# A three-layer fp32 kernel on one core: load order, the first tiles' preparation and the last tile's way out, rearranged

## The edit

It touches four things. SyncE's queue: the raw weights of pairs 5 to 7 are loaded ahead of sub-tile 1; sub-tiles 2 and 3 move ahead of loads that they followed; the loads of the first raw weights wait until the first tile's f and then x have landed; `load_sums(7)` moves behind a store. The preparation of stage 2: its units are spread anew (scan of sub-tile 1 in unit 8 instead of 11, of sub-tile 2 in 12 instead of 14; the operands' splits in 14 instead of 15), and the weight sums of pairs 6 and 7 are split in units 16 and 17, the last ones in slot `extra`. The start of TensorE's program: another order of the first transposes, and 16 and 10 `ident` transposes. The end: VectorE turns the last stage's banks straight out of PSUM, and each bank is stored as soon as it is turned, half from SyncE's queue and half from ScalarE's.

```diff
+SUMS_SLOT = (0, 1, 0, 1, 0, 1, 1, 1)
-W2_FIRST, W2_STEP = 2, 3
+W2_FIRST, W2_STEP = 3, 3
-COLD1, COLD2 = 12, 24
+COLD1, COLD2 = 16, 10
...
+        def store_last(eng, i, quarters):
+            stage = STAGES - 1
+            n, w = size(stage), width(stage)
+            d, h = banks(stage)[i]
+            at = (STARTS[stage] + h * w) // BLK
+            eng.wait_ge(s_turned, tiles_before(stage) - tiles_before(STAGES1) + i + 1)
+            for q in quarters:
+                eng.dma_start(
+                    out_blocks[d, q, :, at:at + w // BLK, :],
+                    turned[BLK * q:BLK * (q + 1), d * n + h * w:d * n + (h + 1) * w].rearrange("r (b j) -> r b j", j=BLK),
+                ).then_inc(s_out_last, 16)
...
+                    sp.wait_ge(s_ws, max(b for b in range(pair) if SUMS_SLOT[b] == slot) + 1)
...
-            sp.dma_start(rows[:, :], lower_bound.rearrange("(k p) -> k p", p=P)).then_inc(s_rows, 16)
             load_first(sp, f_logit, stage_f, s_f0)
-            for pair in range(RAW):
-                load_raw(pair)
-            sp.wait_ge(s_f0_t, KH)
-            sp.wait_ge(s_x0_t, 1)
-            load_sub(0)
-            load_raw(3)
-            load_raw(4)
-            load_next_sub(1)
-            for pair in range(5, PAIRS):
-                load_raw(pair)
+            sp.dma_start(rows[:, :], lower_bound.rearrange("(k p) -> k p", p=P)).then_inc(s_rows, 16)
+            sp.wait_ge(s_f0, 32)
+            load_raw(0)
+            sp.wait_ge(s_x0, 32)
+            load_raw(1)
+            load_raw(2)
+            sp.wait_ge(s_f0_t, KH)
+            sp.wait_ge(s_x0_t, KH)
+            load_sub(0)
+            for pair in range(RAW, PAIRS):
+                load_raw(pair)
+            load_next_sub(1)
             load_sums(1)
             load_sums(0)
+            load_next_sub(2)
             store_middle(0)
             load_sums(2)
-            load_next_sub(2)
             load_sums(3)
             load_sums(4)
+            load_next_sub(3)
             load_sums(5)
-            load_next_sub(3)
             load_sums(6)
-            load_sums(7)
             for stage in range(2, STAGES1 - 1):
                 store_middle(stage - 1)
+                if stage == 2:
+                    load_sums(7)
                 load_next_sub(sub_of(stage + 1, 1))
...
-            store_out(STAGES - 1)
+            for i in range(4):
+                store_last(sp, i, (0, 1))
...
+            pool.wait_ge(s_state, KH)                 # GpSimd, ahead of the down weights' low parts
...
-                if s == 1 and j == 7:                 # ScalarE, units of stages 0 and 1
-                    weight_sums_high(PAIRS - 2)
+                if u == 14:
                     for i in range(len(SINGLES)):
                         single_high(2, i)
...
-                if u == PLAIN:                        # ScalarE, from unit 16 on
-                    weight_sums_high(PAIRS - 1)
...
                 keep_product(u, BANK_A, KEEP_U2, 4)
+                if u in (PLAIN, PLAIN + 1):
+                    weight_sums_high(6 + u - PLAIN)
...
+            for i in range(4):                        # ScalarE, at the end
+                store_last(act, i, (2, 3))
...
-                if j == 3 or (s == 1 and j == 6):     # VectorE, units of stages 0 and 1
-                    scan(s + 1, h if j == 3 else 1)
-                if s == 1 and j == 3:
-                    transpose_f(sub_of(2, 1))
+                if u == 3:
+                    scan(1, 0)
+                if u == 8:
+                    scan(2, 0)
+                if u == 9:
+                    sum_early(2)
+                if u == 12:
+                    scan(2, 1)
...
+                if u in (0, 5, 9):
+                    transpose_f((0, 5, 9).index(u))
...
+                if u == 14:
+                    for i in (0, 1):
+                        single_low(2, i)
+                if u == 15:
+                    for i in (2, 3, 4):
                         single_low(2, i)
...
+                if stage < STAGES - 1:                # VectorE, turn
+                    dve.wait_ge(s_taken, tiles_before(stage) + i + 1)
+                    src = sent[:, 2 * d + h, 0:w]
+                else:
+                    dve.wait_ge(s_down, chunk_end(last_unit(stage), 1) - len(banks(stage)) + i + 1)
+                    src = S[:, 2 * d + h, 0:w]
...
+            pe.wait_ge(s_f0, 32)                      # TensorE, at the start
+            transpose_first(stage_f, 0, 0, s_f0_t)
             pe.wait_ge(s_rows, 16)
             nc.tensor.transpose(U[:, BANK_C, 0:KH], rows[:, :], ident[0:KH, 0:KH]).then_inc(s_bound_t, 1)
-            transpose_first(stage_f, 0, s_f0, s_f0_t, True)
-            transpose_first(stage_x, 2, s_x0, s_x0_t, False)
+            pe.wait_ge(s_x0, 32)
+            transpose_first(stage_x, 2, 0, s_x0_t)
+            transpose_first(stage_f, 0, 1, s_f0_t)
+            transpose_first(stage_x, 2, 1, s_x0_t)
```

More of the change, by code:

```diff
@@ L121, in build @@
         raw = [keep.rearrange("p a n -> p (a n)"), sent.rearrange("p a n -> p (a n)"), extra[:, 6 * SUB:9 * SUB]]
-        sums_raw = [raw[0], raw[2]]
+        sums_raw = [(raw[0], raw[2])[slot] for slot in SUMS_SLOT]
         next_raw = extra[:, 6 * SUB:6 * SUB + 8 * P]
@@ L288, in load_sums @@
             def load_sums(pair):
+                slot = SUMS_SLOT[pair]
                 if pair < 2:
@@ L408, in _ @@
             for pair in range(PAIRS):
-                pool.wait_ge(s_raw_sums[pair % 2], 16 * (pair // 2 + 1))
-                sums(lambda i: sums_raw[pair % 2][:, i * P:(i + 1) * P], s_wsums, 4 * pair)
+                slot = SUMS_SLOT[pair]
+                pool.wait_ge(s_raw_sums[slot], 16 * SUMS_SLOT[:pair + 1].count(slot))
+                sums(lambda i: sums_raw[pair][:, i * P:(i + 1) * P], s_wsums, 4 * pair)
             def pace(pair, step):
```

93 lines of the change are left out of this document (43 added, 50 removed).

## What the kernel has to compute

```python
sig = 1 / (1 + exp(-f_logit))                      # x, f_logit: 6080 tokens x 256
f = lower_bound + (1 - lower_bound) * sig
h = f[:, t] * h + (1 - f[:, t]) * x[:, t]          # a scan over the tokens, y[:, t] = h
g1 = leaky(y @ w_in);   z = g1 @ w_out             # 256 -> 2048 -> 256, slope 0.01
g2 = bend(z @ w2_in);   out = g2 @ w2_out          # 256 -> 2048 -> 256, (h+1)^2/4 between -1 and 1
```

## Baseline

| | us |
|---|---|
| three runs, median (lowest to highest) | 1055.88 (1053.82 to 1056.85) |
| the profiled execution, its own time | 1056.29 |
| its span | 1054.2 |
| TensorE busy in it | 1011.8 (96%) |
| VectorE, ScalarE, GpSimd busy | 798.9, 680.5, 201.9 |
| mean granted TensorE clock | 0.989 |

### One profiled run, no edit

How to read it: one execution, slowest core, us unless ns; L and a number is a source line. 1 busy time by engine, 2 the same in 40 slices (tenths; PEclk the granted TensorE clock), 3 DMA queues, 4 the chain that set the end, 5 groups by cost and what they waited for, 6 DMA issues and landing times.

```text
span 1054.2 us, 11838 instructions
## 1 busy us (share of the span) xinstructions
PE 1011.8 (96%) x4397; PEld 825.0 (78%) x4397; DVE 798.9 (76%) x823; ACT 680.5 (65%) x959; POOL 201.9 (19%) x191
## 2 busy tenths in 40 slices
PE   8898899999999999999989999999999999999996
PEld 7786688888888888888867868877776786887885
DVE  4546777777766866854578898898889889888885
ACT  5565667767777677665755656566565666566653
POOL 2214233443333400030022050022004004000000
PEclk9899899999999999999999999999999999999998
DMA  6515144244254140063430011110210201100112
GB/s 175 120 38 95 46 115 96 81 104 115 79 142 115 55 100 1 1 217 118 164 100 1 1 41 21 21 40 4 37 41 1 41 1 38 28 14 1 21 21 37
DMA packets 160477, 65.45 MB, mean 62 GB/s; under 512 B 142626, under 2 KB 149924, under 8 KB 160420
## 3 DMA queue, kind: packets, MB, share of 16 engines
q1 hardware_dynamic: 156356, 48.51, 19.3%
q0 software_dynamic: 3584, 15.73, 4.0%
q10 hardware_dynamic: 480, 0.46, 0.2%
HBM read 40.70 MB, written 23.99 MB: 61 GB/s over the span
## 4 chain that ended last, share of the span: by engine, by line
PE 72%; DVE 13%; ACT 7%; issue 4%; SPq 2%; DMA 2%; POOL 0%; DVEq 0%; ACTq 0%
PE S L1044 37%; PE U L1028 33%; DVE G L842 3%; DVE H L837 2%; ACT G L571 2%; DVE H L817 2%; ACT keep L536 2%; DVE extra L832 2%; PE U L995 2%; SPq L271 2%; ACT extra L551 2%; DVE H L825 1%; DVE VF L799 1%; DVE extra L852 1%; PE S L979 0%
## 5 line engine op out<-in xcount | busy, mean ns | idle before, releaser
L1044 PE MATMUL S<-G,W_down 128*128 128x512 f32 (+2 forms) x2304 | 571.7, 390 | 11.5 <-DVE G L842 11.5
L1044 PEld LDWEIGHTS S<-G,W_down 128*128 128x128 f32 x2304 | 434.8, 189 | 101.9 <-DVE G L842 12.6
L1028 PE MATMUL U<-VF,W_up 128*128 128x512 f32 (+1 forms) x1848 | 468.6, 393 | 19.4 <-ACT keep L536 8.4
L1028 PEld LDWEIGHTS U<-VF,W_up 128*128 128x128 f32 x1848 | 343.9, 188 | 107.1 <-ACT keep L536 17.0
L842 DVE TENSOR_TENSOR G<-H,G 128x1024 fp32r<-128x1024 f32 (+3 forms) x208 | 245.4, 1180 | 109.9 <-ACT G L571 108.9
L536 ACT ACTIVATE keep<-U 128x512 f32<-128x512 f32 (+1 forms) x352 | 207.6, 590 | 186.5 <-PE U L1028 186.2
L571 ACT ACTIVATE G<-H 128x1024 fp32r<-128x1024 f32 (+3 forms) x208 | 200.8, 985 | 8.7 <-DVE H L837 6.2
L551 ACT ACTIVATE extra<-extra,half 128x1024 f32<-128x1024 f32 (+1 forms) x96 | 109.3, 1139 | 117.5 <-DVE extra L832 117.3
L837 DVE SCALAR_TENSOR_TENSOR H<-H,extra 128x1024 f32<-128x1024 f32 (+1 forms) x96 | 124.1, 1302 | 35.0 <-ACT extra L551 35.0
L825 DVE TENSOR_TENSOR H<-U,keep 128x1024 f32<-128x1024 f32 (+1 forms) x88 | 107.2, 1218 | 46.6 <-ACT keep L536 45.5
L817 DVE TENSOR_TENSOR H<-U,keep 128x1024 f32<-128x1024 f32 (+1 forms) x88 | 106.7, 1213 | 30.7 <-PE U L1028 20.4
(11 more groups left out here) (75 smaller groups left out, 348.5 us busy)
## 6 DMA issues: line engine op xcount, KB each, us to landing
ready_up<-G POOLq DMA_DIRECT2D x8, 896.0 KB, 3.9
W_up<-ready_up SPq DMA_DIRECT2D x8, 896.0 KB, 5.1
extra<-in_f_logit_dram SPq DMA_DIRECT2D x44, 128.0 KB, 3.3
extra<-in_x_dram SPq DMA_DIRECT2D x44, 128.0 KB, 3.4
middle<-sent SPq DMA_DIRECT2D x22, 256.0 KB, 2.8
V<-middle SPq DMA_DIRECT2D x5, 1024.0 KB, 5.2
out_dram<-extra SPq DMA_DIRECT2D x40, 128.0 KB, 2.7
ready_down<-G POOLq DMA_DIRECT2D x8, 512.0 KB, 2.9
```

Of the source, the lines that this page charges most:

```text
L1028: mm = nc.tensor.matmul(U[:, bank, 0:w], w_form(j, wp, a), v_form(stage, vp, b), start=fresh and i == 0, stop=i == 2, skip_group_check=True)
L1044: mm = nc.tensor.matmul(S[:, 2 * d + h, 0:w], W_down[:, j, wp, at], g_of(u, e, gp)[:, h * w:(h + 1) * w], start=j == 0 and e == 0 and k == ...
```

## Measured

Faster: a run takes 1.5% less time than it did.

| | before | with the change |
|---|---|---|
| median of four runs each, us (lowest to highest) | 1055.87 (1053.82 to 1056.85) | 1039.22 (1038.13 to 1040.58) |
| the profiled execution, its own time | 1056.29 | 1038.13 |
| its span | 1054.2 | 1036.3 |

The ratio is 0.9845, its 95% interval 0.9825 to 0.9866: 16.6 us saved where 17.1 were forecast. The median is 0.4 us from the 1038.8 of the prediction.

What follows compares the result with a forecast made beforehand. TensorE's three stalls were taken as the bound; 7.1 + 5.8 + 5.7 - 1.3 - 1.4 + 1.2 = 17.1 us saved gave 1038.8. Bounds 1035.1 to 1042.9, widened to 1044.6 for (a) and half a microsecond lower for (b).

Steps and rivals of the forecast that it cites:

- What bounds the kernel: Whole kernel: TensorE works nearly all the span; three long waits in the first 125 us cost 7.1, 5.8 and 6.4 us.
- First stall: Stage 0: raw weights of pair 5, issued behind sub-tile 1, no longer wait for the queue; gain 7.1 us.
- (d): Rival, unit 5: sub-tile 1, behind six weight transfers, holds up `transpose_f`; slower, 1057 us or more; chance 0.02.
- Second stall: Stage 1: sub-tile 2 goes ahead of the store and sums, its work spread; gain 5.8 us.
- (a): Rival: one stall stays because sub-tile 1 or 2, or pair 5's sums, come late; price 5.8, 1044.6 us; chance 0.13.
- Third stall: Start of stage 2: pair 6's split leaves the way of the operands; gain 6.4 less 0.7, 5.7 us.
- Unit 17: Before unit 18: ScalarE waits for sums whose load, `load_sums(7)`, stands behind a store; loss 1.3 us, between 0.5 and 2.1.
- The start: First microseconds: f lands at 5.7, drive at 10.8, fewer idle transposes let TensorE's clock fall; loss 1.4 us, bounds 0 and 2.7.
- The end: Last banks: turned straight out of PSUM, so DMA engines start 1.2 us earlier and stay full; gain 1.2, between 0.5 and 2.0.
- The sum: Whole kernel: all gains less losses give 17.1 us saved, a median of 1038.8 us.
- (c): Rival, stages 0 and 1: removing waits moves nothing since ScalarE and VectorE were themselves too slow; 1056 us; chance 0.02.
- (b): Rival: the start and unit 17 cost nothing and the queue's pair of stores gives more; 1035 to 1036 us; chance 0.08.

Runs made afterwards that it cites:

- the first experiment: Kernel before, with only the raw weights of pairs 5 to 7 moved ahead of sub-tile 1 in SyncE's queue: 1048.11 us, ratio 0.9929.
- the combined kernel: Changed kernel with pair 7's sums ahead of the store, the old queue head without waits, 22 and 24 idle transposes, 12 near the end: 1036.07 us, ratio 0.9825.

## Looking back

### Why the prediction was right, step by step

**What bounds the kernel: right.** Three stalls of TensorE in a kernel that is otherwise its work, each traced to a transfer that came late. Two of these stood behind others in SyncE's queue. The third did not: before `load_sums(6)` went out at 105.53 the queue stood from 104.35 on for the slot, which VectorE's split of an earlier pair had to free; there the change takes the operands out from behind the sums and leaves the load where it is. The experiments that moved only transfers took out the first stall whole and a good third of the second.

**First stall, 7.1: right.** 6.7 by the stretches, where VectorE's wait for sub-tile 0 is in it; 7.1 by the rows of the experiment alone, 7.5 by its median. The margin that was worked out for sub-tile 1 was there: issued from 31.42 to 38.66, and `transpose_f` at 45.82 did not wait. Rival (d) needed it 17 us later than that.

**Second stall, 5.8: right in size (5.9), with a part unstated.** The prediction named the queue as the cause and counted the new spread in the same term, without pricing either alone. The rows divide it: 2.1 from the queue, shown by the experiment, and 3.8 that are ascribed to giving `transpose_x(1)` and `transpose_f(2)` three units instead of two between them. Without the spread rival (a) would have been largely true.

**Third stall, 5.7: 6.3.** The term was under-sized by the 0.7 that was set for the split of T1 and for the sums of pair 5 behind sub-tile 3. Stage 2's first products follow the last `down` directly, at 98.23 behind 96.87. ScalarE's operand splits, which stood behind the split of pair 6 until 112.30 before, are now early:

```profile
92.80 2.70 ACT L552 ACTIVATE VF<-V 128x512 fp32r<-128x512 f32 x5
```

The first two sums of pair 5 did take 0.66 and 0.91 us beside VectorE instead of 0.46 undisturbed, and ScalarE's split went out at 96.55, early enough. The lower bound of that term, nothing, was the right value.

**Unit 17, -1.3: -1.8.** The mechanism was right, and the total from issue to finished sums, taken between 4.6 and 6.2, was 5.9. But the parts were divided wrongly. The landing was carried over from the earlier trace rows as 2.75 us, and was 4.1 behind two stores of 256 KB. The sums, held to be the slow part beside a busy VectorE, took their undisturbed 1.85 us (113.46 to 115.3; 1.84 in the earlier trace rows): GpSimd's first, at 113.46, took 0.47 while VectorE's L838, with one input in PSUM and one in SBUF, ran beside it until 113.95. So with the landing of the earlier trace rows, 1.3 us shorter, the loss would have been about 0.4, an estimate from these rows. The Trainium skill, page "SBUF — State Buffer", section "Who interferes with whom", says that a VectorE instruction with at most one SBUF input, outside its 2-port modes, does not hold GpSimd up; here the trace agrees.

**The start, -1.4: -1.2, by other steps than worked out.** The failed step is the landing of f: "I put its landing at 5.7 (bounds 5.2 and 6.1)", and it was 6.83. The first drive came at 10.35 all the same, not at 10.8, since TensorE turned f faster. These are the weight loads of f's and x's transposes, ns min/median/max, in the changed kernel:

```profile
L1010 PEld LDWEIGHTS S<-ident,extra x16: 135/140/231, 6.8 to 9.8; 128*128 128x128 f32 x12, 64*128 64x128 f32 x4
```

and before:

```profile
L979 PEld LDWEIGHTS S<-ident,extra x16: 179/202/230, 6.1 to 10.4; 128*128 128x128 f32 x12, 64*128 64x128 f32 x4
```

By then TensorE had done nothing but `ident` transposes from 1.53 on, sixteen of them instead of twelve. The Trainium skill, page "TensorE: Matmul & The Clock Gate", section "Part 4: PE-mode transpose", says that transposes don't bring the high level about; here the trace disagrees for the second time after the earlier trace rows, with 140 ns against 231. What was gained there was lost later: 16.30 to 19.4 at 0.50, as predicted in kind ("What moves is TensorE's warmth"), and VectorE's two lows in 2.22 us instead of 1.34, beside GpSimd's subtractions. The 0.2 us set aside for such overlaps had the other sign.

A wait that the prediction left out decides what remains of this. VectorE stood 0.86 us for sub-tile 0's x; before the change it turned that sub-tile at 21.02 without waiting. The sub-tile's eight transfers were issued from 10.82 to 17.78 then and from 10.22 to 18.90 now, with the raw weights, which wait for f and x, just ahead of them. That the weights slow them is argued, not shown; in the five profiles in which the weights don't wait VectorE doesn't either, with the waits it did in four of seven. The first `down` is a poor measure of the start for this reason. In the eight profiles of the changed kernel and its single edits it comes between 18.25 and 21.51, and stage 1 begins between 53.78 and 55.23 without following it: a first `down` at 21.51 went with 54.71, one at 20.45 with 54.86. Against the first experiment, which has the old start and the first stall removed (53.28), the changed kernel begins stage 1 1.6 us late. Start and stage 0 together gained 5.5 us where 5.7 were forecast.

**The end, 1.2: 1.0, and 1.55 by chance.** The stores are bound by the DMA engines, as argued. They begin 1.27 us earlier and give 0.26 back on the way, hence 1.0. The prediction took the low level at the end as given in both kernels; it is not, and the profiled execution of the changed kernel has 1.55 us from that, of which 1.3 are lost again behind the wait of 2.17 us at 524. So the low level was not only "in the first microseconds of stage 0" either, as the prediction wanted.

**The sum.** 17.1 against 16.6 is closer than its terms: they missed by 0.1 to 0.6 us each in both directions, and the stretch from unit 18 to the last `down`, on which the change does next to nothing, took 904.7 to 907.1 us in eleven profiles. That the total came within half a microsecond is in part luck.

**The rivals.** (a), (c) and (d) did not happen in the changed kernel. Of (b) nothing did: the start and unit 17 cost 1.2 and 1.8, and the second queue gave no more. What came out better than forecast is the third stall's full gain, which is no part of (b).

### What to carry to other kernels

Where one queue issues everything, look for the transfer that an engine waits for and then at what stands ahead of it: moving six weight loads past eight input loads gave 7.1 us by the rows, 7.5 by the medians, with no other edit. The earlier place is worth its full price only if the buffer is free by then: ask which instruction frees it and how many units lie between that and the next reader, and move the work as well if they are too few. A small load put behind stores costs their time too (4.1 us to land instead of 2.6), and a wait of TensorE can cost nearly its own length again in the clock behind it (1.55 us behind one of 1.85), so short ones are worth removing too.

### What the runs showed of the hardware

- A wait of 1.85 us before the last 24 products was followed by the low clock (7.04 to 7.06 us) in 5 of 11 profiles, among them that of the kernel before, and by the high one (5.49 to 5.51, and 2.90 for the first twelve) in 6. The wait of 2.17 us at the start of layer 2 was followed by the low clock in the 6 profiles whose last 24 products were at the high one, and by the high clock in the other 5: each of the 11 profiles paid for exactly one of the two, 1.3 or 1.55 us. In the combined kernel, whose last wait is 0.54, neither was followed by the low clock. Why the two exclude each other these runs don't show. The gaps of 3.9 to 4.4 us were followed by the low clock each time, that of 1.99 too. So one end read by itself shows 1.55 us more or less without any cause in the kernel.
- Loads of f and x issued at the same moment from two queues landed f at 6.8 to 6.9 us in six of eight profiles; issued 0.4 us apart, with x first, f landed at 5.7 to 6.15 in all four. That they get in each other's way in the DMA engines is argued from this and not shown: neither was loaded alone.
- Groups of six products in stage 0 start either 1.215 or 1.24 us apart, at a granted clock of 1.00. In the changed kernel it is 1.215 up to VectorE's scan wait and 1.24 behind it (27.74, 28.96, 30.17 against 39.98, 41.22, 42.46), and in the kernel before too. With twenty-four transposes it is the other way round (18.25, 19.49, 20.73 against 38.24, 39.45, 40.67), and in some profiles 1.215 throughout. It costs some 0.3 us and stays unexplained.
- Also open is the clock in the first 20 us. Twenty-four transposes brought the thirteen products to the high level in one kernel and not in the other, and which of the differences between the two decides, or chance, these runs don't tell.
